# Spare products around the first gather and in the last slot of a routed expert layer, with the slots' loop one turn shorter

**Profile.** The page is one execution under the profiler, slowest core; times in us unless marked ns, Lnnn a source line. Parts: engine busy times, 40 slices in busy tenths (PEclk is TensorE's granted clock), DMA queues, the critical chain, the costliest instruction groups (busy, mean ns, idle before and its releaser), DMA issues. The chain is left out here.

```text
span 999.1 us, 25505 instructions
## 1 busy us (share of the span) xinstructions
PE 918.2 (92%) x9652; PEld 774.9 (78%) x9653; DVE 595.7 (60%) x1207; ACT 477.6 (48%) x850; POOL 257.9 (26%) x249
## 2 busy tenths in 40 slices
PE   4898998999998899999999999999971899999996
PEld 3687887888777688888888888888861788988895
DVE  7788787888874766545445445455446344454543
ACT  4576666666766655434344444344330233333331
POOL 3666566666650000000000000000001232333232
PEclk8999999999999999999999999999995899999999
DMA  6133233333213796564675766755549989617610
GB/s 152 50 82 82 72 86 77 85 85 84 69 35 113 249 313 243 205 240 162 243 233 201 246 212 221 249 192 207 212 170 371 384 309 362 221 44 283 247 57 11
DMA packets 97279, 178.77 MB, mean 179 GB/s; under 512 B 7866, under 2 KB 66546, under 8 KB 97200
## 3 DMA queue, kind: packets, MB, share of 16 engines
q1 hardware_dynamic: 93392, 169.54, 51.2%
q0 software_dynamic: 2944, 6.75, 2.0%
q10 hardware_dynamic: 864, 1.34, 0.4%
HBM read 111.09 MB, written 68.92 MB: 180 GB/s over the span
## 5 line engine op out<-in xcount | busy, mean ns | idle before, releaser
L1052 DVE TENSOR_TENSOR g<-r 128x512 f32<-128x512 f32 x96 | 66.5, 692 | 175.8 <-ACT r L986 175.5
L986 ACT ACTIVATE r<-bank_d 128x512 f32<-128x512 f32 x96 | 57.4, 598 | 209.3 <-PE bank_d L1123 209.3
L1443 POOL MEMSET xg<- 128x393 f32 x1 | 0.4, 428 | 447.0 <-POOLq L840 447.0
L483 DVE TENSOR_TENSOR yh<-bank_a,ch 128x512 f16<-128x512 f32 x144 | 92.6, 683 | 34.3 <-PE bank_a L614 34.3
L1121 PE MATMUL bank_d<-gh,wo_l 128*128 128x512 f32 x288 | 112.9, 392 | 0.0
L1123 PE MATMUL bank_d<-gh,wo_h 128*128 128x512 f32 x288 | 112.3, 390 | 0.0
L1122 PE MATMUL bank_d<-gl,wo_h 128*128 128x512 f32 x288 | 112.2, 390 | 0.0
L1121 PE MATMUL bank_d<-xh,wi_l 128*128 128x512 f32 x270 | 106.9, 396 | 0.0
L1122 PE MATMUL bank_d<-xl,wi_h 128*128 128x512 f32 x270 | 105.2, 389 | 0.0
L1123 PE MATMUL bank_d<-xh,wi_h 128*128 128x512 f32 x270 | 105.1, 389 | 0.0
L335 ACT ACTIVATE P<-bank_a 128x512 f16<-128x512 f32 x120 | 65.3, 596 | 79.3 <-PE bank_a L632 79.3
(11 more groups left out here) (190 smaller groups left out, 2013.5 us busy)
## 6 DMA issues: line engine op xcount, KB each, us to landing
er<-w SPq DMA_DIRECT2D x48, 512.0 KB, 5.2
w_high<-eh SPq DMA_DIRECT2D x48, 512.0 KB, 2.7
w_low<-el SPq DMA_DIRECT2D x48, 512.0 KB, 3.9
w1h<-w_high SPq DMA_DIRECT2D x8, 1536.0 KB, 6.9
w1l<-w_low SPq DMA_DIRECT2D x8, 1536.0 KB, 10.5
w2h<-w_high SPq DMA_DIRECT2D x8, 1536.0 KB, 14.2
w2l<-w_low SPq DMA_DIRECT2D x8, 1536.0 KB, 18.3
x_rows<-row SPq DMA_DIRECT2D x24, 196.5 KB, 3.3
```

What stands on the lines that cost most here:

```text
L483: nc.vector.tensor_tensor(even(heads(yh[:, l - 1], g), l), packed(g, l), even(ch[:, l + 1, :].unsqueeze(1), l).broadcast_to([128, H, C // ...
L1052: nc.vector.tensor_tensor(g[:, f % 2], r[:, f % 2], r[:, f % 2], ALU.mult).then_inc(g_done, 1)
```

**Timings so far.**

- time, median of 3 runs: 1004.15 us (1004.14 to 1005.81)
- profiled execution: own time, and span of its trace: 1000.89 us, 999.1 us
- mean granted TensorE clock: 0.976 of full speed
- TensorE (PE) busy: 918.2 us, 92% of the span
- VectorE (DVE), ScalarE (ACT), GpSimd (POOL) busy: 60%, 48%, 26%

**Task.**

```python
def _moe2_ref(x, w_skip, w_gate, w1, w2):          # 8 experts, 384 -> 1024 -> 384
    do_compute = x @ w_skip > 0
    out = x.copy()
    xc = x[do_compute]
    logits = xc @ w_gate
    e_idx = np.argmax(logits, axis=1)
    ...                                             # softmax; gate_w is the chosen one's weight
    for e in range(E):
        mask = e_idx == e
        h = np.maximum(xc[mask] @ w1[e], 0.0)
        y[mask] = gate_w[mask, None] * (h @ w2[e])
    out[do_compute] = xc + y
```

**Patch.** TensorE gets products whose result nobody reads (`keep_busy`: f16 constants, 128 rows, 512 columns, into a PSUM bank that is not used here): 24 after the last routing product, 4 between the first transposes and the first `up`, 7 in the last slot between `hT` and `down`. All engines' loops run one turn fewer (`last` = `n` - 1, at least 1), and the rest of the last slot stands behind the loop without the `up` and the `xT` of slots that don't exist. `down` waits for the low parts of its input in two halves instead of for both at once.

```diff
-            link(nc.vector.tensor_copy(sizes[:, 0:1], tend[:, NE - 1:NE]))
+            link(nc.vector.tensor_scalar(sizes[:, 0:1], tend[:, NE - 1:NE], 2.0, -1.0, ALU.max, ALU.add))
...
         # scalar
-            with act.Fori(0, n) as i:
+            with act.Fori(0, last) as i:
                 h_high(i)
                 exps(i)
                 relu(i + 1)
                 x_high(i + 2)
+            h_high(last)
+            exps(last)
...
         # vector
-            with dve.Fori(0, n) as i:
+            with dve.Fori(0, last) as i:
...
+            h_low(last)
+            shift(last)
+            weigh(last)
+            finish(last)
...
         # gpsimd
-            with pool.Fori(1, n + 1) as i:
+            with pool.Fori(1, last + 1) as i:
                 gather(i + 2)
                 scatter(i - 1)
-            pool.wait_ge(gathered, n * 16 + 48)
-            pool.wait_ge(scattered, n * 16 + 16)
+            scatter(last)
+            pool.wait_ge(gathered, last * 16 + 48)
+            pool.wait_ge(scattered, last * 16 + 32)
...
         # tensor
+            def keep_busy(n):
+                for _ in range(n):
+                    mm(bank[:, 7, :], ch[:, 0, :], ch[:, 0:4, :], start=True, stop=True)
...
             last.then_inc(table_ready, 1)
+            keep_busy(24)
             pe.sem_inc(y_ready, 1)
             pe.wait_ge(routed, 1)
-            n = number(pe, sizei[0:1, 0:1], SLOTS)
+            last = number(pe, sizei[0:1, 0:1], SLOTS, 1)
...
             def down(i):
                 b = number(pe, meta[0:1, 1, bass.ds(i, 1)], BUFS - 1)
                 pe.wait_ge(row_done, i + 1)
-                pe.wait_ge(hTl_done, i * 2 + 2)
                 for f in range(NF2):
+                    if f % 4 == 0:
+                        pe.wait_ge(hTl_done, i * 2 + f // 4 + 1)
                     last = product(...)
                 last.then_inc(y_ready, 1)

             xT(0)
+            keep_busy(4)
             up(0)
             xT(1)
-            with pe.Fori(0, n) as i:
+            with pe.Fori(0, last) as i:
                 hT(i)
                 up(i + 1)
                 xT(i + 2)
                 down(i)
+            hT(last)
+            keep_busy(7)
+            down(last)
```

More of the change, by code:

```diff
@@ L1175, in _, with experts @@
             loop(pe, body, lambda tb: [rows(tb, j) for j in range(BT)])
-def experts(nc, x2, parts1, parts2, cf, out, s_const, choice):
+def experts(nc, x2, parts1, parts2, cf, ch, out, s_const, choice):
     f32, f32r, bf16, i32 = mybir.dt.float32, mybir.dt.float32r, mybir.dt.bfloat16, mybir.dt.int32
@@ L1244, in c16, with number @@
             return cr16[:, where[name]]
-        def number(engine, ap, top):
-            return engine.value_load(ap, min_val=0, max_val=top)
+        def number(engine, ap, top, least=0):
+            return engine.value_load(ap, min_val=least, max_val=top)
         block = ctx.enter_context(nc.Block())
@@ L1281, in _ @@
             act.wait_ge(routed, 1)
-            n = number(act, sizei[0:1, 0:1], SLOTS)
+            last = number(act, sizei[0:1, 0:1], SLOTS, 1)
             def x_high(i):
@@ L1376, in _ @@
             dve.wait_ge(routed, 1)
-            n = number(dve, sizei[0:1, 0:1], SLOTS)
+            last = number(dve, sizei[0:1, 0:1], SLOTS, 1)
             def keep(i, k):
@@ L1484, in _ @@
             pool.wait_ge(routed, 1)
-            n = number(pool, sizei[0:1, 0:1], SLOTS)
+            last = number(pool, sizei[0:1, 0:1], SLOTS, 1)
             gather(1)
             gather(2)
-            with pool.Fori(1, n + 1) as i:
+            with pool.Fori(1, last + 1) as i:
                 gather(i + 2)
                 scatter(i - 1)
-            pool.wait_ge(gathered, n * 16 + 48)
-            pool.wait_ge(scattered, n * 16 + 16)
+            scatter(last)
+            pool.wait_ge(gathered, last * 16 + 48)
+            pool.wait_ge(scattered, last * 16 + 32)
         @block.tensor
@@ L1604, in program @@
             dense(nc, w1, w2, parts1, parts2, cf, x2, out, logits, s_const, early, choice)
-        experts(nc, x2, parts1, parts2, cf, out, s_const, choice)
+        experts(nc, x2, parts1, parts2, cf, ch, out, s_const, choice)
 def kernel(q, k, v, beta, moe_w_in, moe_w_out, moe2_w_skip, moe2_w_gate, moe2_w1, moe2_w2):
```

**Effect.** The edit saved 0.59% of the run time.

Median of 11 runs 999.43 us (997.15 to 1003.09), beside 1005.42 us of the kernel before in 11 runs (1003.49 to 1007.57). The ratio is 0.9941, 95% interval 0.9925 to 0.9957: faster by 6.0 us, with an interval of about 4.3 to 7.5 us. 999.6 us was forecast.

A forecast was written before the change was run, and what follows sets the result against it. TensorE paces the slots, so gains at the start and end of the chain of waits should come off the time: 1004.15 - 2.4 (start) - 2.2 (end) = 999.6 us, range 997.8 to 1001.9, chance 0.82 faster.

The forecast's parts named there:

- The spare products lift the clock before the first `up`: Start, TensorE under the first gather: 24 spare products take about 8.4 us, fill the 8.32 us gap; first `up` ends near 778.6.
- The gain at the start, 2.4 us, is bound by the gathers, not by TensorE: Start: second transposes wait for their gather, 1.7 us sooner; third gather then starts about 0.7 us sooner still; 2.4 us taken.
- The last `down` starts 2.2 us sooner without the needless `up`: Last slot: `down` starts at 984.1, after the low parts' first half, instead of waiting behind an unread `up` until 986.27.
- The strongest way to the other side: Rival: clock low through 24 products (10.3 us), start wins nothing; cold code costs the end its 2.2 us; 1004.3 us.
- the hand-over: Last slot, between the first half of the low parts being done and the last `down` starting: 0.2 us.
- The seven products end before the low parts are there: Last slot, between `hT` and `down`: seven spare products, about 1.6 us, end before `down` can start at 984.1.

**Why the prediction was right.**

The main cause is shown: the change is two separate gains of some 2 to 3 us each on the path that sets the end. The spare products around the first gather alone (put into the kernel before) made it faster by 2.8 us at the medians (ratio 0.9973, 0.9953 to 0.9993), the shorter loop and last slot alone by 3.2 us (0.9972, 0.9955 to 0.9990); multiplied, 0.9945, where the whole change has 0.9941 (999.43 us; 999.6 was forecast). Which of the two groups of spare products at the start (24 under the gather, 4 behind the first transposes) brings how much was not tried.

- *The spare products lift the clock before the first `up`.* Right, by another series than assumed. The prediction gave the 24 products 8.4 us, just the 8.32 us gap under the gather, by the pace at which the clock had risen in the old first `up`, 5.8 us after its start. They took 6.8 us and left 1.7 us idle, as the clock was at 1.00 some 2.9 us after their start. In all six traced executions with them they took 6.8 to 7.4 us, always less than the gap.
- *The gain at the start, 2.4 us, is bound by the gathers, not by TensorE.* Right in kind, and mis-sized. With a fast first `up` the second transposes wait 0.8 us for their gather and the third 1.95 us. The prediction took the third gather's earlier start, 2.4 us, for the gain, as if it took as long as before. It was issued 2.7 us sooner, but took 6.96 us, where it had taken 6.04 in the trace of before; of 2.7 us 1.8 were left. That the earlier start made it longer is not shown: with the old start it took 6.04 us in one execution and 7.47 in another, with the spare products 6.19 to 6.96 in six. The third transposes started 23.3 to 25.3 us after the routing (mean 24.2) in the six executions with the spare products, and 25.9 and 26.2 in the two without.
- *The last `down` starts 2.2 us sooner without the needless `up`.* Right; 2.5 us from the last `hT` to the last row (9.96 to 7.49). The prediction left out that VectorE, behind its loop instead of at its head, starts on the low parts 0.2 us sooner. With `down` waiting for both halves of the low parts at once, 0.6 of the 2.5 us were lost.
- *The strongest way to the other side: a clock that stays low through all 24 products, and cold code behind the loop.* Neither came. The clock rose within the 24 products in all six executions. Behind the loop, in code that had not run before, `down` started 0.2 us after the first half of the low parts was done, the hand-over that the prediction had put there.
- *The seven products end before the low parts are there.* Right: behind them TensorE idles 0.36 us until the low parts release `down`. What they are for, the prediction didn't say. Without them nothing was lost in two executions, and 1.6 us in a third, in which the clock fell; in that one it had fallen twice before in the same layer, so how much the seven guard is open.

By the traces the two stretches make 4.3 us (1.8 and 2.5) and the turns between them 0.3; counted from the routing's end to the end, the two traced executions differ by 4.7 us. The 6.0 us at the medians have an interval of 4.3 to 7.5, which holds this. The traced execution of before was a quick one (1000.89 us, below all 11 timed runs), so the two traces can't show the whole difference; where the other 1.3 us lie was not found and is not claimed.

That the forecast of the time came so close, 999.6 against 999.43 us, is partly luck: it took 4.6 us off 1004.15 us, the median of three runs. In 11 runs the kernel before stands at 1005.42 us and the gain is 6.0, and the two errors, 1.3 and 1.4 us, cancel.

**What to carry to other kernels.**

Where TensorE waits in a gap and then begins a critical stretch at the low clock, products that nobody reads can pay: size them to end before the wait does, and read off the *next* wait how much of the gain is left; here the transposes behind the faster `up` waited 0.84 and 1.95 us for their gathers. Look at that next wait for the clock too: behind it the clock fell in two of six executions with the spare products, and about 1.4 us were lost. A loop that runs ahead does work in its last turn that nobody needs: look at what stands in front of the last useful step, and take it out by putting the rest of the last turn behind the loop.

**What the runs showed of the hardware.**

Without the seven spare products TensorE idles 1.87 us before the last `down`. In one of three executions of this kernel the granted clock fell behind it from 1.00 to 0.50, some 1.4 us after work had begun again (at about 986.1); it was back at 1.00 by 989.5, in unbroken work. In the same execution it fell in the first `up`, behind idle times of 1.38 and 0.51 us; five other executions with the same products came through idle times of 1.1 to 1.7 and 0.51 us there at 1.00.

Behind the wait for the third gather the clock fell in three of the eight traced executions (idle times of 1.87, 1.88 and 2.59 us) and not in the other five (1.15, 1.35, 1.95, 1.96 and 1.97 us). From the first `down` to the last `hT` it then took 191.2 to 191.5 us, otherwise 189.7 to 190.1. So near 1.9 us the length of the idle time alone does not tell whether the clock falls.

The Trainium skill (TensorE: Matmul & The Clock Gate, Part 1: The HAM clock gate) says that the same kernel has different numbers of products at the low clock from run to run. The six executions with the spare products agree: the clock was at 1.00 between 2.9 and 4.2 us after the first of them.

The first three gathers, of 128 rows each and issued between the loads of weights, took 5.5 to 7.5 us at a DMA share of about 1.0, wherever the chain of waits shows them. The third took 6.04 us in the kernel before and 6.2 to 7.5 us in the other seven executions, the longest with the old start: a gather's time read from one trace can be off by over 1 us in another.
